# VectorE's order around attention's normalisation, the setup's load order and three smaller moves, in an attention-to-experts kernel

### Which function is being tuned?

```python
# q, k, v: (4, 8, 576, 64); f: (4, 8, 576)
scores = q @ k.T / sqrt(64); cum = cumsum(log(clip(f, 1e-4, 1)))
scores = where(causal, scores + cum[:, None] - cum[None, :], -1e9)
attn = softmax(scores); x = (attn @ v) as (2304, 512) tokens
# experts
logits = normalised(x) @ normalised(emb).T / tau      # emb (8, 512)
e = argmax(logits); gate = softmax(logits)[e]
x = gate * (relu(x @ w1[e]) @ w2[e])                   # w1 (8, 512, 1024), w2 (8, 1024, 512)
# dense layer
out = softplus(x @ w_in) @ w_out                       # w_in (512, 2048), w_out (2048, 512)
```

### What does the change do?

- In the steps 18 and later VectorE's routing pieces stand ahead of the normalisation. In steps 24 and 25 the low parts of q and k (heads 26 and 27) are made behind the second evacuation. One small routing instruction moves from step 28 to 29.
- In step 0 the embedding work stands ahead of the cast of head 2's q.
- The first score unit takes block 2 (384 columns) before block 0 (128 columns).
- At the setup the rows of the cumulative sum for heads 0 and 1 are copied by four transfers of two rows on SyncE's queue, where eight of one row went by SyncE's and ScalarE's; the store of the sums and the first load of vT come behind the load of head 2's q and k. VectorE makes the low parts of head 0, GpSimd only those of head 1. The triangle matrix for the ranks is made later, with a semaphore of its own.
- The low parts of the last half of `w_out` are made in eight pieces of one 128x512 block, where there were two of 128x2048, and TensorE waits for each block by itself.

```diff
--- before.py
+++ after.py
@@ -41,7 +41,7 @@
 NBLK = B * NB
 
 SCOL = [0, 1024, 128, 512, 1280]
-UNITS = [[0, 2], [3], [4, 1]]
+UNITS = [[2, 0], [3], [4, 1]]
 NU = len(UNITS)
 PCOL = [sum(WIDTH[:i]) for i in range(NB)]
 
@@ -224,7 +224,7 @@
 
 
         f_loaded, emb_loaded, tau_loaded = sem("f_loaded"), sem("emb_loaded"), sem("tau_loaded")
-        const_ready, ident0, iota_ready = sem("const_ready"), sem("ident0"), sem("iota_ready")
+        const_ready, tri_ready, ident0, iota_ready = sem("const_ready"), sem("tri_ready"), sem("ident0"), sem("iota_ready")
         decay_zero = sem("decay_zero")
         rows_set, v_ones, q2_ones, psum_zeroed, zeros_set = sem("rows_set"), sem("v_ones"), sem("q2_ones"), sem("psum_zeroed"), sem("zeros_set")
         pads_set, ppad_set = sem("pads_set"), sem("ppad_set")
@@ -297,6 +297,10 @@
 
             return WL0 + (e - 1) * CHUNKS + (c + 1)
 
+        def out_count(f_):
+
+            return wl_count(9, f_ // 4) if f_ < 8 else wl_count(9, 1) + (f_ - 7)
+
         def wcols(e_par, low, c):
             a = e_par * SLOT + low * HALF + c * CH
             return W[:, a:a + CH]
@@ -354,16 +358,17 @@
             sp.wait_ge(rows_set, 1)
             sp.wait_ge(q2_ones, 1)
             sp.wait_ge(cum_ready, 3)
-            for part in range(2):
-                row = cum_hl[0:1, part, :].bitcast(F32)
-                sp.dma_start(q2[part:part + 1, 0, 0:S].bitcast(F32), row).then_inc(first_loaded[0], 16)
-                sp.dma_start(k2[2 + part:3 + part, 0, :].bitcast(F32), row).then_inc(first_loaded[0], 16)
-            sp.dma_start(cum_dram, cum_hl[:, :, :].bitcast(F32)).then_inc(cum_stored, 16)
-            load_vT(0, 0)
+            for h in range(2):
+                row = cum_hl[h:h + 1, :, :].bitcast(F32)
+                sp.dma_start(q2[0:2, h, 0:S].bitcast(F32), row).then_inc(first_loaded[h], 16)
+                sp.dma_start(k2[2:4, h, :].bitcast(F32), row).then_inc(first_loaded[h], 16)
             for h in range(2):
                 sp.wait_ge(kl_done, h + 1)
                 sp.wait_ge(qh1_done, h + 1)
                 load_qk(h + 2, h)
+                if h == 0:
+                    sp.dma_start(cum_dram, cum_hl[:, :, :].bitcast(F32)).then_inc(cum_stored, 16)
+                    load_vT(0, 0)
             sp.wait_ge(scores_ready, NU)
             sp.wait_ge(cum_stored, 16)
             load_decay(2, 0)
@@ -473,9 +478,6 @@
             pool.affine_select(out=tail, in_=tail, compare_op=ALU.is_ge, fill=-1e9, base=0,
                                pattern=[[-1, P]], channel_multiplier=1).then_inc(const_ready, 1)
 
-            pool.affine_select(out=tri[:, :], in_=ones[:, :], compare_op=ALU.is_gt, fill=0.0, base=0,
-                               pattern=[[1, P]], channel_multiplier=-1).then_inc(const_ready, 1)
-
             pool.memset(p_sb[:, :, PCOL[-1]:PWIDTH], 0.0).then_inc(ppad_set, 1)
 
             def paddings():
@@ -486,6 +488,8 @@
             def constants():
                 kw = dict(allow_small_or_imprecise_dtypes=True)
 
+                pool.affine_select(out=tri[:, :], in_=ones[:, :], compare_op=ALU.is_gt, fill=0.0, base=0,
+                                   pattern=[[1, P]], channel_multiplier=-1).then_inc(tri_ready, 1)
                 token = x_all[:, :, XTOK].rearrange("p (b i) -> p b i", b=B)
                 pool.iota(token, pattern=[[S, B], [P, NB]], base=0, channel_multiplier=1, **kw).then_inc(iota_ready, 1)
                 pool.iota(wE[:, :], pattern=[[-1, E]], base=E, channel_multiplier=0, **kw).then_inc(iota_ready, 1)
@@ -508,12 +512,12 @@
                 pool.wait_ge(kl_done, h + 1)
 
 
-            pool.wait_ge(const_ready, 3)
+            pool.wait_ge(const_ready, 2)
             pool.wait_ge(q2_ones, 1)
             pool.wait_ge(pads_set, 2)
             pool.wait_ge(ppad_set, 1)
-            for h in range(2):
-                low_qk(h, h, 0)
+            pool.wait_ge(kl_done, 1)
+            low_qk(1, 1, 0)
             paddings()
             constants()
             pool.wait_ge(iota_ready, 8)
@@ -574,7 +578,13 @@
                 low_parts(i * 2 + 2, 0)
                 low_parts(i * 2 + 3, 1)
             low_parts(8, 0)
-            low_parts(9, 1)
+            low_parts(9, 1, [0, 1])
+            for f_ in range(8, FC2):
+                c, a = f_ // 4, f_ % 4 * DM
+                if f_ % 4 == 0:
+                    pool.wait_ge(wh_done, 9 * CHUNKS + (c + 1))
+                pool.tensor_tensor(wcols(1, 1, c)[:, a:a + DM], RAW[c][:, a:a + DM], wcols(1, 0, c)[:, a:a + DM].bitcast(F32),
+                                   ALU.subtract).then_inc(wl_done, 1)
 
 
             for g in range(GROUPS):
@@ -665,8 +675,8 @@
                 if u == 2:
                     act.wait_ge(enb_ready, 1)
                     act.wait_ge(cum_stored, 16)
-                    act.wait_ge(first_loaded[0], 64)
-                    act.wait_ge(first_loaded[1], 64)
+                    act.wait_ge(first_loaded[0], 32)
+                    act.wait_ge(first_loaded[1], 32)
                     first_cast(i, first_raw[0], i * 16 + 16)
                 if u == 3:
                     first_load(i + 2, w2[0:1, bass.ds(i * 512, 512), :].rearrange("o (k p) f -> p (o k) f", p=P), first_raw[1])
@@ -711,13 +721,6 @@
                 act.activation(ROUTE[g]["ex"][:, :, :], ROUTE[g]["shn"][:, :, :], ACT.Exp).then_inc(route_act, 1)
 
             high_k(0, 0, 0)
-            act.wait_ge(cum_ready, 3)
-            act.wait_ge(rows_set, 1)
-            act.wait_ge(q2_ones, 1)
-            for part in range(2):
-                row = cum_hl[1:2, part, :].bitcast(F32)
-                act.dma_start(q2[part:part + 1, 1, 0:S].bitcast(F32), row).then_inc(first_loaded[1], 16)
-                act.dma_start(k2[2 + part:3 + part, 1, :].bitcast(F32), row).then_inc(first_loaded[1], 16)
             high_k(1, 1, 0)
             act.preload_act_table_set("natural_log_exp_and_others")
             batch = []
@@ -853,6 +856,8 @@
                 nv.tensor_tensor(k2[hi, r, :], qk_raw[hi, r, 1, :], k1[hi, r, :].bitcast(F32), ALU.subtract).then_inc(kl_done, 1)
 
             high_q(0, 0, 0)
+            low_q(0)
+            low_k(0)
             high_q(1, 1, 0)
 
             def embeddings():
@@ -879,7 +884,7 @@
 
             def maxima(h, s, units):
                 if isinstance(h, int) and h == 0 and units[0] == 0:
-                    dve.wait_ge(const_ready, 3)
+                    dve.wait_ge(const_ready, 2)
                 for u in units:
                     blocks = UNITS[u]
                     dve.wait_ge(scores_ready, h * NU + (u + 1))
@@ -1067,9 +1072,9 @@
                 if h == 28:
                     place(1)
                     shift(1)
-                    then(nv.tensor_scalar(early_rows[:, 0:1], ROUTE[1]["base"][:, 0:1], float(EARLY_TILES * P), None, ALU.min))
                 if h == 29:
                     gate(1)
+                    then(nv.tensor_scalar(early_rows[:, 0:1], ROUTE[1]["base"][:, 0:1], float(EARLY_TILES * P), None, ALU.min))
                     then(nv.tensor_copy(tab[:, TAB_EARLY:TAB_EARLY + 1], early_rows[0:1, 0:1]))
 
             def dve_step(h, s):
@@ -1079,27 +1084,26 @@
                     evac(h - 1, s - 1, 0)
                 if has(h, 0, NH):
                     maxima(h, s, [2])
+                if isinstance(h, int) and h == 0:
+                    embeddings()
                 if has(h, 0, NH - 2):
                     high_q(h + 2, s, (h + 2) // 2 if isinstance(h, int) else batch[0] * 4 + (s + 2) // 2)
+                if has(h, 1, NH + 1):
+                    evac(h - 1, s - 1, 2)
                 if isinstance(h, int) and h + 2 in DVE_LOW:
                     if h + 2 == DVE_LOW[0]:
                         dve.wait_ge(kl_done, DVE_LOW[0])
                     low_q(h + 2)
-                if has(h, 1, NH + 1):
-                    evac(h - 1, s - 1, 2)
-                if isinstance(h, int) and h + 2 in DVE_LOW:
                     low_k(h + 2)
+                if in_tail(h):
+                    early_routing(h)
                 if has(h, 2, NH + 2):
                     normalize(h - 2, s - 2)
-                if isinstance(h, int) and h == 0:
-                    embeddings()
                 if isinstance(h, int) and h == 1:
                     turned_embeddings()
                     copy_ve(0, 0)
                 if not (isinstance(h, int) and h == 0) and has(h, 0, NH) and s % 2 == 0:
                     copy_ve(h, s)
-                if in_tail(h):
-                    early_routing(h)
 
             for h in range(2):
                 dve_step(h, h)
@@ -1300,7 +1304,7 @@
                         y_row(g + 1, 1 - par, (f_ - 3) // 3)
                     if not last and f_ in (5, 8, 11):
                         if f_ == 5 and isinstance(g, int) and g == 0:
-                            dve.wait_ge(wl_done, wl_count(9, CHUNKS - 1))
+                            dve.wait_ge(wl_done, out_count(FC2 - 1))
```

(8 more changed lines are left out.)

### Where does the old version spend its time?

One profiled execution on the slowest core, in us unless ns is written; L12 is line 12 of the kernel. 1 busy time (PEld: TensorE's weight loads), 2 busy tenths in 40 slices (PEclk: granted clock), 3 DMA queues, 4 the chain that ended last, 5 costly groups with the idle time before them and its releaser, 6 DMA issues.

```text
span 957.7 us, 17093 instructions
## 1 busy us (share of the span) xinstructions
PE 928.7 (97%) x5380; PEld 819.6 (86%) x5381; DVE 559.7 (58%) x1404; ACT 403.5 (42%) x694; POOL 320.0 (33%) x167
## 2 busy tenths in 40 slices
PE   7999999999897999999999999999999999999997
PEld 4999999889886788888888889898999989899896
DVE  7677778897675666565667654344443444444433
ACT  6577678666543313013331533333333333333332
POOL 7366563353317737436766520100100100100101
PEclk9899999999999999999999999999999999999999
DMA  6674664585256745525676110000000100000000
GB/s 155 182 178 108 173 155 117 115 246 121 83 209 220 222 141 202 181 88 178 219 248 211 36 42 12 34 23 12 34 23 12 41 14 11 33 0 0 34 1 34
DMA packets 56158, 99.26 MB, mean 104 GB/s; under 512 B 23664, under 2 KB 23664, under 8 KB 55600
## 3 DMA queue, kind: packets, MB, share of 16 engines
q1 hardware_dynamic: 38480, 49.61, 19.3%
q10 hardware_dynamic: 14720, 39.60, 12.9%
q0 software_dynamic: 2912, 9.46, 2.7%
HBM read 80.88 MB, written 17.75 MB: 103 GB/s over the span
## 4 chain that ended last, share of the span: by engine, by line
PE 87%; DVE 6%; DMA 3%; issue 3%; SPq 1%; ACT 0%; POOL 0%; DVEq 0%; POOLq 0%; ACTq 0%
PE ps L1623 20%; PE ps L1636 20%; PE ps L1564 11%; PE ps L1544 10%; PE ps L1395 9%; PE ps L1379 5%; PE ps L1356 5%; PE ps L1412 2%; PE ps L1553 2%; DMA x_raw<-xs_dram 1%; DMA vT_ring<-vT 1%; PE ps L1526 1%; PE ps L1499 1%; PE ps L1610 1%; DVE tile_meta L1218 1%
## 5 line engine op out<-in xcount | busy, mean ns | idle before, releaser
L1636 PE MATMUL ps<-W,ghl 128*128 128x512 f32 x864 | 215.4, 394 | 1.3 <-DVE ghl L1281 1.3
L545 POOL TENSOR_TENSOR W<-raw,W 128x2048 fp32r<-128x2048 f32 x36 | 165.3, 4616 | 104.8 <-ACT W L772 104.8
L1623 PE MATMUL ps<-yTh,W 128*128 128x384 f32 x768 | 197.6, 338 | 0.0
L1636 PEld LDWEIGHTS ps<-W,ghl 128*128 128x128 f32 x864 | 160.4, 188 | 32.1 <-DVE ghl L1281 1.6
L1275 DVE SCALAR_TENSOR_TENSOR sp_a<-ps,sp_a 128x384 f32<-128x384 f32 x96 | 53.4, 557 | 208.1 <-ACT sp_a L806 208.1
L802 ACT ACTIVATE sp_a<-ps 128x384 f32<-128x384 f32 x96 | 47.3, 492 | 252.4 <-PE ps L1623 248.6
L1623 PEld LDWEIGHTS ps<-yTh,W 128*128 128x128 f32 x768 | 139.9, 188 | 6.9
L583 POOL DMA_INDIRECT out<-out_sb,out_row x18 | 17.3, 961 | 380.9 <-DVE out_sb L1294 378.8
L772 ACT CAST W<-raw 128x2048 fp32r<-128x2048 f32 x36 | 67.1, 1907 | 180.5 <-PE ps L1564 63.8
L1623 PE MATMUL ps<-yTl,W 128*128 128x384 f32 x384 | 129.4, 337 | 0.0
L1395 PE MATMUL ps<-v_ring,pT_sb 128*128 128x100 f32 (+1 forms) x960 | 120.7, 268 | 1.1 <-DVE lgh L920 0.9
(11 more groups left out here) (272 smaller groups left out, 1270.9 us busy)
## 6 DMA issues: line engine op xcount, KB each, us to landing
raw<-w ACTq DMA_DIRECT2D x25, 1024.0 KB, 6.3
qk_raw<-qkT SPq DMA_DIRECT2D x64, 288.0 KB, 4.4
ys_dram<-y_sb SPq DMA_DIRECT2D x21, 256.5 KB, 5.8
x_raw<-xs_dram SPq DMA_DIRECT2D x20, 257.0 KB, 4.7
vT_ring<-vT SPq DMA_DIRECT2D x16, 288.0 KB, 4.9
v_ring<-v SPq DMA_DIRECT2D x32, 128.0 KB, 4.0
first_raw<-w ACTq DMA_DIRECT2D x4, 1024.0 KB, 5.8
raw<-w_in ACTq DMA_DIRECT2D x4, 1024.0 KB, 5.2
```

The costliest lines, as they stand in the source:

```text
L545: pool.tensor_tensor(wcols(par, 1, c), RAW[c][:, :], wcols(par, 0, c).bitcast(F32), ALU.subtract).then_inc(wl_done, 1)
L1623: ins = pe.matmul(bank(f_ % 2, GN), W[:, a:a + P], y[par][:, c, :], start=(m == 0), stop=(m == 3 * DC - 1))
L1636: ins = pe.matmul(bank(2 + k), ghl[:, (f_ + 2) % 4, part, k * P:k * P + P], W[:, a:a + DM], start=(f_ == 0 and m == 0), stop=(f_ == FC2 - ...
```

### How fast was the old version?

| | |
|---|---|
| median of 3 runs | 956.36 us (955.93 to 956.67) |
| profiled execution | 959.45 us, its span 957.7 us |
| mean granted TensorE clock | 0.992 |
| TensorE matmuls (PE) busy | 928.7 us (97%) |
| TensorE weight loads (PEld) busy | 819.6 us (86%) |
| VectorE (DVE) busy | 559.7 us (58%) |
| ScalarE (ACT) busy | 403.5 us (42%) |
| GpSimd (POOL) busy | 320.0 us (33%) |
| chain that ended last | PE 87%, DVE 6%, DMA 3%, issue 3% |

### What was predicted before the run?

The prediction took TensorE, busy 97% of the span, as the bound. Its terms, 3.5 + 2 + 3 + 0.5 = 9 us less, gave about 947.5 us, taken as 948, range 943 to 953.5.

### Faster or slower?

The edit saved 0.67% of the run time.

| | before | changed |
|---|---|---|
| median | 956.44 us (955.93 to 956.67, 4 runs) | 950.78 us (949.69 to 954.61, 4 runs) |
| ratio to before | | 0.9933 (95% interval 0.9912 to 0.9955) |
| profiled execution, its span | 959.45 us, 957.7 us | 954.61 us, 952.8 us |
| mean granted clock | 0.992 | 0.993 |
| PE / DVE / ACT / POOL busy | 928.7 / 559.7 / 403.5 / 320.0 us | 926.9 / 567.9 / 403.4 / 318.6 us |

The medians differ by 5.7 us; the ratio, 0.9933, makes it 6.4 us (4.3 to 8.4). Both profiles are of long executions: that of the changed kernel is the slowest of its four, and that of the kernel before took 959.45 us, 2.8 us over the slowest of the timed ones (956.67). The two spans differ by 4.9 us, and that difference is what the traces can explain.

A forecast was written before the change was run, and what follows sets the result against it.

The forecast's parts named there:

- 2 us for the clock: Start, 20 to 30 us: shorter gap keeps TensorE's clock up, up to 4 us at one half, so 2 us less.
- 3 us for routing: Attention, heads 18 to 29: routing pieces put into VectorE's idle time save about 3 of TensorE's 4.9 us evacuation waits.
- a term put at 0: Finer last weight pieces of w_out: remove no wait that the profile shows, 0 us.
- the later phases: Phases after attention: TensorE's own, so they move forward whole; no further gain counted.
- The term of 3.5 us: Start: fewer row copies, earlier load of head 2, embedding work put into the wait for it; 3.5 us less.
- strongest rival: Routing pieces awaiting ScalarE or ranks delay normalisation and products with v; clock drops as long; about 959 us, slower 0.03.
- the 0.5 us of the forecast: Routing stretch, 241 to 248 us: clock dip to 0.76, worth 1.7 us, may partly go; 0.5 us less.

### Why was the prediction right, and where its terms were not?

The prediction said 948 us (943 to 953.5), faster. Measured were 950.8 us, and 952.8 us in a second timing, on a chip on which the kernel before took 957.3. The direction and the largest cause, the start, were right; of the 9 us of its sum 6.4 came by the first ratio (0.9933) and 4.7 by the second (0.9951). There was luck in it too: two terms of its sum, 2 us for the clock and 3 us for routing, can't be found in the traces as forecast, and a term put at 0, the finer weight pieces, showed 1.3 us there; the wide range covered that.

**The main cause is the start.** VectorE had held head 1's maxima behind the cast of head 2's q, which waited for its load, and behind 2.0 us of embedding work (the forecast had 1.6). With that work put into the wait for the load, and with the load and the low parts of head 0 sooner, the maxima began (with the reset of negmax) at 16.79 instead of 19.50 us and the scores of head 2 at 24.04 instead of 26.76. The kernel before, and then the changed one:

```profile
19.50 0.06 DVE L886 MEMSET negmax<- 128x1 f32 x1
...
26.76 3.65 PE L1356 MATMUL ps<-k,q 128*128 128x128 f32 x12
```

```profile
16.79 0.06 DVE L891 MEMSET negmax<- 128x1 f32 x1
...
24.04 3.65 PE L1360 MATMUL ps<-k,q 128*128 128x384 f32 x12
```

TensorE, which is busy 97% of the span, kept that lead: 2.8 us at head 18 of the 4.9 us at the end. It was 4.2 us where the expert loop begins and 3.2 us where the dense layer begins, so the later phases did not quite move forward whole, as the forecast had them do; the dense layer then added 1.7. The changed kernel without the new routing order still took only 0.9942 of the time before (5.6 us less). The term of 3.5 us measured 2.7 in the traces: with only the embedding work put back the lead at head 2 fell to 0.6 us, so 2.1 are that work's place and 0.6 the rest; the kernel before with only that work moved led by 1.8 us at head 2, and by 2.2 from head 3 on. In time the second of these gained 1.4 us (0.4 to 2.5), and the first took 0.9954 against the changed kernel's 0.9933 and 0.9951, which doesn't resolve it. No run has the whole start alone, so its share is shown by the traces and not by a time. Head 2's q and k landed near 14.7 us instead of 16.2, but the cast came at 15.90, since the embedding work was still running.

**The clock's 2 us did not come as forecast.** The forecast gave one half to a clock that stays up through the shorter gap. TensorE still idled 2.59 us, and the granted clock was 0.50 from 22 to 28 us; the twelve score matmuls of head 2 took 3.65 us in both traces, where those of head 0, at the full clock, took 2.03. The transposes ahead of them ran faster (0.66 instead of 1.12 us, twice), but TensorE then idled 1.46 us where it had idled 0.36, so nothing of that was left at head 2. How soon the clock came back is not the start's doing alone. The mean granted clock from 14 to 32 us was 0.72 in the kernel before and in its copy with finer weight pieces, but 0.81 with only the routing order moved, where the start is the old one as well; that execution gained 0.8 us between heads 2 and 3. Of the eight profiles of the changed kernel and its variants seven show 0.81 and one 0.62. The changed kernel's second profile gained 0.8 us between heads 2 and 3 too, while its first lost 0.3. So the new start may help the clock back sooner, but these profiles don't show that it does.

**Of the routing term of 3 us little or nothing is left.** The forecast was that routing pieces, put into VectorE's idle time, would spare most of the 4.9 us for which TensorE waited for evacuations. They did (0.6 us left), but the pieces now held back the normalisation, and TensorE waited 5.8 us in 7 waits before it could multiply the next probabilities by v: this is the mechanism that the forecast had named as its strongest rival, and it took back the gain, though not the start's: the waits of both kinds from 150 to 300 us were 5.8 us before and 6.4 us after. The step that failed is the counting of one side of the exchange only. The clearest case is a piece that itself waits for ScalarE. Step 29 in VectorE's timeline of the changed kernel:

```profile
241.47 0.23 DVE L1039 TENSOR_REDUCE second_ssum<-second_ex 128x5 f32<-128x40 f32 x1 [1.49 <-ACT second_ex L721]
...
242.89 0.17 DVE L913 TENSOR_SCALAR den<-ps 128x5 f32<-128x5 f32 x1
...
244.05 0.88 PE L1399 MATMUL ps<-v_ring,pT_sb 128*128 128x100 f32 x6 [1.41 <-DVE lgh L925]
```

The products with v were over at 240.3 us; VectorE idled 1.49 us for the exponential, did its five pieces, and only then began to normalise, so TensorE stood 1.41 us. With the new order alone on the kernel before the time fell by 1.7 us (interval 0.4 to 3.1); taking it out of the changed kernel cost nothing that can be measured (0.9942, against 0.9933 and 0.9951), and the lead even grew by 2.1 us from head 18 to 31 without it, against 1.2 with it. How much of a microsecond the order is worth beside the new start stays open.

**The dip of the clock near 245 us comes by chance.** It went, as the forecast half expected, but it was also gone in the changed kernel with the old routing order, where TensorE had the very same wait of 1.95 us in front of it:

```profile
237.53 0.65 PE L1384 MATMUL ps<-ident,p_sb 128*128 128x128 f32 x4 [1.95 <-DVE pT_sb L904]
```

```profile
242.01 1.08 PE L1389 MATMUL ps<-ident,p_sb 128*128 128x128 f32 x4 [1.96 <-DVE pT_sb L909]
```

Behind the first the windows show a clock of 1.00 throughout; behind the second, the kernel before with finer weight pieces, 0.52 and 0.62 for four microseconds, and the step took 10.6 instead of 9.0 us. The next step was shorter behind the dip (7.9 instead of 8.5 us), so the dip cost 1.0 us in all. Five profiles have a wait of 1.8 to 2.0 us there, and three of them the dip. The six with the whole new order have 1.4 us waits for the normalisation instead, and none of them a dip. The order may thus spare the chance of it, which six profiles don't prove; but in those two steps they take 18.3 us, where the old order without a dip takes 17.4 to 17.6 and with it 18.4 to 18.6. So one trace's gain there is in part the chance of one execution, and the 0.5 us of the forecast is neither confirmed nor refuted. The Trainium skill, "TensorE: Matmul & The Clock Gate", Part 1, calls the number of slow matmuls at a kernel's start run-variable. Behind this kernel's first long wait it varied as well (the 0.72 and 0.81 above, for one and the same start); what the page says of a kernel's first matmuls no run here was made to show.

**The finer weight pieces were put at 0, and the traces show 1.3 us.** In the kernel before, and again with the pieces made whole, VectorE's subtraction of two 128x384 tiles took 4.83 us, and TensorE waited 1.3 us for its result. In the kernel before:

```profile
551.43 4.83 DVE L1281 TENSOR_TENSOR ghl<-sp_a,ghl 128x384 fp32r<-128x384 f32 x1
```

```profile
PE ps L1636 <- DVE ghl L1281: 1.3, 1, 1.3
```

With pieces a quarter as long:

```profile
543.33 10.93 POOL L586 TENSOR_TENSOR W<-raw,W 128x512 fp32r<-128x512 f32 x8 [8.14 <-ACT W L775]
```

```profile
548.64 1.53 DVE L1285 TENSOR_TENSOR ghl<-sp_a,ghl 128x384 fp32r<-128x384 f32 x1
```

The subtraction took 1.53 us beside pieces of 1.37 us (10.93 / 8), and TensorE did not wait. The forecast said that these pieces remove no wait that the profile shows, but the profile before shows this one; it was a wait for VectorE, which was blocked behind GpSimd's long instruction. The Trainium skill, "SBUF — State Buffer", section "Who interferes with whom", says that a VectorE instruction with two SBUF inputs and a GpSimd instruction that reads SBUF exclude each other for a whole instruction; the trace agrees, since 4.83 us is the rest of a 4.65 us GpSimd instruction (half of 9.30 us for two) plus VectorE's own time, and the same subtraction took 0.56 us with no GpSimd instruction beside it. In time the finer pieces alone gave 0.6 us less, from 1.7 less to 0.5 more, and their removal from the changed kernel a ratio of 0.9967, 1.5 to 3.3 us worse by the changed kernel's two timings, with intervals that overlap: the sign fits, and neither run resolves a gain in time.

**Why profiles of one kernel differ by microseconds.** The changed kernel's executions lay between 949.7 and 954.6 us, as wide as its gain. One place that the profiles show is the load of a routed tile near 294 us: VectorE's small copy before it ends with a GpSimd instruction, the same instruction's end releases a 1 MB weight load 0.2 us ahead of the tile's, and TensorE took the tile up 5.3 to 8.1 us after its load went out; TensorE's waits for routed tiles were 0.6 to 4.1 us in ten of the eleven traces. With GpSimd's instructions there cut into quarters the tile's load went out first, TensorE waited for no tile, and the span was 946.2 us, the shortest of all; but its executions still spread from 947.7 to 956.2 us, so this place is not the only source of the spread. Another is the clock's low stretches: among 19 executions of the kernel before on one chip (955.2 to 962.8 us) those with a lower mean granted clock (0.988 to 0.995) were the slower ones on the whole (correlation -0.71). What is left stays open.

### What carries over to other kernels?

Where an engine that feeds the bottleneck waits for a load early in the kernel, put work that is ready into that wait: here 2.0 us of work moved ahead of one cast gave TensorE a lead of 1.8 to 2.2 us that lasted through attention (1.4 us, 0.4 to 2.5, in time). Work moved ahead of a step to fill its idle time must be priced on both sides, by what it lets go sooner and by what it now holds back, above all if it waits for a third engine. And when a short VectorE operation on SBUF takes microseconds, look at what GpSimd was running; shorter GpSimd instructions bound that wait (1.5 instead of 4.8 us here) at a cost of 0.15 us for each further instruction. And a dip of the clock in one profile should be looked for in a second one before an edit is credited with removing it.

### What did the runs show of the hardware?

- A VectorE copy of 128x2 elements from SBUF to SBUF took 0.16 us at its shortest, and 3.2 to 4.6 us where a 4.6 us GpSimd subtraction was running; it then ended within 0.1 us of that subtraction's end.
- Sixteen GpSimd subtractions of 128x512 took 20.0 us where four of 128x2048 took 18.2: the shorter instructions cost 0.15 us each for the twelve more.
- The same wait of TensorE (1.95 and 1.96 us, step 29) left the granted clock at 1.00 in two profiles (the changed kernel with the old routing order; the kernel before with only the embedding work moved) and was followed by some 4 us at 0.50 to 0.67 in two others (the kernel before; the same with finer weight pieces).
